# First block's attention with buffers and PSUM banks of its own for each of its four pairs of heads

## The diff under test

All four pairs of the first block get q, k and v buffers of their own (36 KB per partition, in the room in which weight pieces 14 and later are put afterwards; the pieces are placed from the other end for that), loads without waits, and two PSUM banks of their own each, which take the scores, then the transposed probabilities, then the output in turn. The subtraction of the maximum moves from VectorE to GpSimd in this block. TensorE issues all four scores first; after each pair's transposes it works the first MLP tile's matmuls for the pair before, and the first three parts of the second tile ahead of the last output product. Weight piece 0 is loaded and split before the first exponential, pieces 1 and 2 between the pairs, and pieces 3 to 5 after them (before: 0 to 3 between the pairs, 4 and 5 after). The next block's first q, k and v are loaded without waits, and the order of the later loads differs.

```diff
--- before.py
+++ after.py
...
-FIRST_LOADS = [("qk", 2), ("pieces", 3), ("qk", 3), ("v", 1), ("masks", 0), ("v", 2), ("pieces", 4), ("v", 3),
-               ("pieces", 6), ("qk", 4), ("pieces", 8), ("v", 4), ("pieces", 14), ("qk", 5), ("pieces", 16),
-               ("v", 5), ("pieces", 22), ("qk", 6), ("pieces", 24), ("v", 6), ("pieces", 30), ("qk", 7),
-               ("pieces", N1), ("v", 7)]
+FIRST_LOADS = [("pieces", 12), ("qk", 5), ("pieces", 16), ("v", 5), ("pieces", 22), ("qk", 6), ("pieces", 24),
+               ("v", 6), ("pieces", 30), ("qk", 7), ("pieces", N1), ("v", 7)]
...
+        first = ExitStack()
+        with first:
+            first_q = sb("first_q", [P, NPAIR, TB], F32, first)
+            first_k = sb("first_k", [P, NPAIR, NG * GK], F32, first)
+            first_v = sb("first_v", [GK, NPAIR, 2, NG, HD], F32, first)
+        w_lo = sb("w_lo", [P, N1, PIECE], F32R)
         w_hi = sb("w_hi", [P, N1, PIECE], F32R)
-        w_lo = sb("w_lo", [P, N1, PIECE], F32R)
         stage = sb("stage", [P, STAGES, PIECE], F32)
...
+        def q_of(n):
+            return q_sb[:, :] if n >= NPAIR else first_q[:, n, :]
+        def k_of(n):
+            return k_sb[:, :] if n >= NPAIR else first_k[:, n, :]
+        def v_of(n):
+            return v_sb[:, :, :, :] if n >= NPAIR else first_v[:, n, :, :, :]
         def piece(which, n):
...
             main, extra = (w_hi, w_hi_extra) if which == "hi" else (w_lo, w_lo_extra)
-            return main[:, at, :] if at < N1 else extra[:, at - N1, :]
+            return main[:, N1 - 1 - at, :] if at < N1 else extra[:, at - N1, :]
...
-        first_s_ps, first_t_ps = [ps[:, 2:4, :], ps[:, 4:6, :]], ps[:, 6:8, :]
-        first_o_ps = [ps[:, i, :] for i in (0, 1)]
+        first_ps = [ps[:, i:i + 2, :] for i in (4, 6, 0, 2)]
         out_ps, gate_ps, val_ps = ([ps[:, i, :] for i in banks] for banks in (range(4), (4, 5), (6, 7)))
...
         sb_in = sem("sb_in")
+        first_qk_in = [sem(f"first_qk_in{i}") for i in range(NPAIR)]
+        first_v_in = [sem(f"first_v_in{i}") for i in range(NPAIR)]
         qk_in = sem("qk_in")
...
         def _(sp):
+            def first_qk(pair):
+                sp.dma_start(first_q[:, pair, :], q_t[0, pair]).then_inc(first_qk_in[pair], 16)
+                sp.dma_start(first_k[:, pair, :], k_t[0, pair]).then_inc(first_qk_in[pair], 16)
+            def first_v_load(pair):
+                sp.dma_start(first_v[:, pair, :, :, :].rearrange("p a g d -> p (a g d)"),
+                             v_t[0, pair]).then_inc(first_v_in[pair], 16)
             def load_qk(n):
-                if n:
+                if n > NPAIR:
                     sp.wait_ge(scores_ready, n)
...
             def load_v(n):
-                if n:
+                if n > NPAIR:
                     sp.wait_ge(o_ready, n)
...
-            load_qk(0)
+            first_qk(0)
             load_mask(1)
-            load_qk(1)
+            load_piece(0)
+            first_qk(1)
+            first_qk(2)
             sp.dma_start(ident[:, :], ident_in).then_inc(ident_in_sem, 16)
-            load_v(0)
-            at = 0
+            first_v_load(0)
+            first_qk(3)
+            load_piece(1)
+            first_v_load(1)
+            load_piece(2)
+            first_v_load(2)
+            first_v_load(3)
+            load_mask(0)
+            sp.dma_start(sb_col[:, :], s_b).then_inc(sb_in, 16)
+            load_qk(NPAIR)
+            load_v(NPAIR)
+            at = 3
             for what, n in FIRST_LOADS:
...
                     load_v(n)
-                elif what == "pieces":
+                else:
                     for i in range(at, n):
...
                     at = n
-                else:
-                    load_mask(0)
-                    sp.dma_start(sb_col[:, :], s_b).then_inc(sb_in, 16)
             for n in range(2 * NPAIR, NB * NPAIR):
...
-            for pair in range(NPAIR):
+            def first_subtract(pair):
+                pool.wait_ge(max_ready, pair + 1)
+                scores = s_of(0, pair).rearrange("p (g k) -> p g k", k=GK)
+                nc.gpsimd.tensor_tensor(scores, scores,
+                                        row_max[:, pair % 2, :].unsqueeze(2).to_broadcast([P, 2 * NPACK, GK]),
+                                        ALU.subtract).then_inc(shifted, 1)
+            def first_normalise(pair):
                 pool.wait_ge(sum_ready, 3 * pair + 3)
...
                                         ALU.mult).then_inc(first_probs_ready, 1)
-                split_weight(pair)
-            for n in range(NPAIR, N1):
+            split_weight(0)
+            first_subtract(0)
+            first_subtract(1)
+            for pair in range(NPAIR):
+                first_normalise(pair)
+                if pair + 2 < NPAIR:
+                    first_subtract(pair + 2)
+                    split_weight(pair + 1)
+            for n in range(NPAIR - 1, N1):
                 split_weight(n)
...
-                pe.wait_ge(qk_in, 32 * (n + 1))
+                if n < NPAIR:
+                    pe.wait_ge(first_qk_in[n], 32)
+                else:
+                    pe.wait_ge(qk_in, 32 * (n - NPAIR + 1))
                 for pack in range(NPACK):
...
                                 banks[half * GQ:(half + 1) * GQ, head, pack * GK:(pack + 1) * GK],
-                                q_sb[head * HD:(head + 1) * HD, g * GQ:(g + 1) * GQ],
-                                k_sb[head * HD:(head + 1) * HD, g * GK:(g + 1) * GK],
+                                q_of(n)[head * HD:(head + 1) * HD, g * GQ:(g + 1) * GQ],
+                                k_of(n)[head * HD:(head + 1) * HD, g * GK:(g + 1) * GK],
                                 start=True, stop=True)
...
                 pe.wait_ge(pt_taken, n + 1)
-                pe.wait_ge(v_in, 16 * (n + 1))
+                if n < NPAIR:
+                    pe.wait_ge(first_v_in[n], 16)
+                else:
+                    pe.wait_ge(v_in, 16 * (n - NPAIR + 1))
                 for g in range(NG):
...
                         last = nc.tensor.matmul(bank[head * HD:(head + 1) * HD, g * GQ:(g + 1) * GQ],
-                                                v_sb[:, head, g, :], pt_sb[:, head, g * GQ:(g + 1) * GQ],
+                                                v_of(n)[:, head, g, :], pt_sb[:, head, g * GQ:(g + 1) * GQ],
                                                 start=True, stop=True)
                 last.then_inc(o_ready, 1)
+            def product_part(bank, n, k):
+                hi, lo = (piece(w, n)[:, k * P:(k + 1) * P] for w in ("hi", "lo"))
+                nc.tensor.matmul(bank, hi, x_hi[:, k, :], start=(k == 0), stop=False)
+                nc.tensor.matmul(bank, hi, x_lo[:, k, :], start=False, stop=False)
+                return nc.tensor.matmul(bank, lo, x_hi[:, k, :], start=False, stop=(k == DK - 1))
...
                         x_parts_ready(k)
-                    hi, lo = (piece(w, n)[:, k * P:(k + 1) * P] for w in ("hi", "lo"))
-                    nc.tensor.matmul(bank, hi, x_hi[:, k, :], start=(k == 0), stop=False)
-                    nc.tensor.matmul(bank, hi, x_lo[:, k, :], start=False, stop=False)
-                    last = nc.tensor.matmul(bank, lo, x_hi[:, k, :], start=False, stop=(k == DK - 1))
+                    last = product_part(bank, n, k)
                 return last
...
                     if f == 0:
-                        if not later(t):
-                            pe.wait_ge(x_ready, DK)
                         pe.wait_ge(y_free, DK * t + d + 1)
...
                 for f in range(NF1):
-                    h_tile(t, f)
+                    if later(t) or f >= 2:
+                        h_tile(t, f)
                     if with_attention and f in S_STEP:
...
-            scores(0, first_s_ps[0])
-            scores(1, first_s_ps[1])
+            def first_tile(f, k):
+                pe.wait_ge(w_ready, 2 * f + 1)
+                pe.wait_ge(x_ready, k + 1)
+                last = product_part(h_ps[f], 2 * f, k)
+                if k == DK - 1:
+                    last.then_inc(h_ready, 1)
             for pair in range(NPAIR):
-                if pair + 2 < NPAIR:
-                    pe.wait_ge(scores_taken, pair + 1)
-                    scores(pair + 2, first_s_ps[pair % 2])
-                if pair == 0:
-                    pe.wait_ge(ident_in_sem, 16)
-                else:
-                    pe.wait_ge(pt_taken, pair)
-                transposes(pair, first_t_ps)
-                if pair >= 2:
-                    pe.wait_ge(x_ready, pair - 1)
-                outputs(pair, first_o_ps[pair % 2])
+                scores(pair, first_ps[pair])
+            pe.wait_ge(ident_in_sem, 16)
+            transposes(0, first_ps[0])
+            outputs(0, first_ps[0][:, 0, :])
+            for pair in range(1, NPAIR):
+                transposes(pair, first_ps[pair])
+                first_tile(0, pair - 1)
```

(44 more changed lines are left out.)

## The computation

```python
def _attn_ref(q, k, v, mem_k, mem_v):        # chunk 32, 16 to the left, 8 to the right, 8 memory tokens
    for c in range(nc):
        q_c = q[:, :, c_start:c_end]
        k_full = np.concatenate([mem_k, k[:, :, l_start:r_end]], axis=2)
        v_full = np.concatenate([mem_v, v[:, :, l_start:r_end]], axis=2)
        scores = scale * np.matmul(q_c, k_full.transpose(0, 1, 3, 2))
        scores = scores - np.max(scores, axis=-1, keepdims=True)
        a = np.exp(scores)
        a = a / (np.sum(a, axis=-1, keepdims=True) + 1e-09)
        out[:, :, c_start:c_end] = np.matmul(a, v_full)

def _moe_ref(x, w_in, w_out, s, b):           # 512 -> 2048 -> 512
    r = np.maximum(x @ w_in, 0.0)
    return (s * (r * r) + b) @ w_out

def _moe2_ref(x, w_gate, w_val, w_out):       # 512 -> 1536 -> 512
    g = x @ w_gate
    return (g * (1.0 / (1.0 + np.exp(-g))) * (x @ w_val)) @ w_out
```

## Baseline

| what | value |
|---|---|
| time, median of 3 | 1242.37 us (1242.04 to 1242.61) |
| the profiled execution | 1241.99 us, its span 1240.2 us |
| TensorE busy | 1203.9 us, 97% of the span |
| VectorE, ScalarE, GpSimd busy | 438.3, 407.2, 55.8 us |
| granted TensorE clock, mean | 0.999 |
| first MLP matmul starts | 52.88 us |
| scores of a pair, 32 small matmuls | 1.56 us |
| mask add, maximum, subtraction on VectorE | 0.96, 0.95, 0.96 us |
| exponential on ScalarE | 0.84 us |
| transposes, copy of them, output product | 1.92, 1.01, 1.98 us |
| weight piece: cast, difference | 0.60, 1.26 us |

### Its profile

The page is one execution under the profiler, slowest core; times in us unless marked ns, Lnnn a source line. Parts: engine busy times, 40 slices in busy tenths (PEclk is TensorE's granted clock), DMA queues, the critical chain, the costliest instruction groups (busy, mean ns, idle before and its releaser), DMA issues.

```text
span 1240.2 us, 15740 instructions
## 1 busy us (share of the span) xinstructions
PE 1203.9 (97%) x6624; PEld 987.1 (80%) x6624; DVE 438.3 (35%) x656; ACT 407.2 (33%) x666; POOL 55.8 (4%) x40
## 2 busy tenths in 40 slices
PE   3699999999999999999999999999999999999998
PEld 2578888888888888888888888888888888888887
DVE  3364444343443345343444232223223223222222
ACT  1355543453454344445552122112113112112111
POOL 0455200000000000000000000000000000000000
PEclk9999999999999999999999999999999999999999
DMA  4344221121111121113331001001001001000000
GB/s 151 111 122 132 79 90 35 34 82 47 45 68 38 45 71 54 34 43 133 102 118 62 1 6 62 1 1 68 1 1 69 1 1 68 1 1 34 1 1 34
DMA packets 24980, 63.33 MB, mean 51 GB/s; under 512 B 2768, under 2 KB 3152, under 8 KB 23376
## 3 DMA queue, kind: packets, MB, share of 16 engines
q1 hardware_dynamic: 21408, 50.80, 12.9%
q10 hardware_dynamic: 3504, 11.54, 2.4%
HBM read 49.74 MB, written 12.58 MB: 50 GB/s over the span
## 4 chain that ended last, share of the span: by engine, by line
PE 96%; DMA 1%; DVE 1%; POOL 1%; ACT 1%; issue 0%; SPq 0%; DVEq 0%; ACTq 0%
PE ps L320 18%; PE ps L322 17%; PE ps L321 17%; PE ps L341 8%; PE ps L342 7%; PE ps L343 7%; PE ps L377 5%; PE ps L375 5%; PE ps L376 5%; PE ps L310 2%; PE ps L301 2%; PE ps L288 2%; DMA k_sb<-k_t 1%; ACT pt_sb L431 0%; POOL w_lo L266 0%; POOL y_sb L272 0%
## 5 line engine op out<-in xcount | busy, mean ns | idle before, releaser
L320 PE MATMUL ps<-x_hi,w_hi 128*128 128x512 f32 x888 | 349.4, 393 | 0.0
L322 PE MATMUL ps<-x_hi,w_lo 128*128 128x512 f32 x888 | 346.6, 390 | 0.0
L321 PE MATMUL ps<-x_lo,w_hi 128*128 128x512 f32 x888 | 346.3, 390 | 0.0
L322 PEld LDWEIGHTS ps<-x_hi,w_lo 128*128 128x128 f32 x888 | 167.1, 188 | 35.4
L320 PEld LDWEIGHTS ps<-x_hi,w_hi 128*128 128x128 f32 x888 | 167.2, 188 | 34.8
L321 PEld LDWEIGHTS ps<-x_lo,w_hi 128*128 128x128 f32 x888 | 167.4, 189 | 34.5
L341 PE MATMUL ps<-hid_hi,w_hi 128*128 128x512 f32 x384 | 154.1, 401 | 0.0
L342 PE MATMUL ps<-hid_lo,w_hi 128*128 128x512 f32 x384 | 150.7, 392 | 0.0
L343 PE MATMUL ps<-hid_hi,w_lo 128*128 128x512 f32 x384 | 150.5, 392 | 0.0
L659 DVE TENSOR_TENSOR hid<-ps,act_a 128x512 f32<-128x512 f32 x72 | 49.8, 692 | 263.9 <-ACT act_a L512 263.9
L512 ACT ACTIVATE act_a<-ps 128x512 f32<-128x512 f32 x72 | 43.0, 597 | 242.6 <-PE ps L322 242.6
(11 more groups left out here) (70 smaller groups left out, 1022.2 us busy)
## 6 DMA issues: line engine op xcount, KB each, us to landing
stage<-w SPq DMA_DIRECT2D x68, 256.0 KB, 2.7
k_sb<-k_t SPq DMA_DIRECT2D x24, 384.0 KB, 3.3
v_sb<-v_t SPq DMA_DIRECT2D x24, 384.0 KB, 3.5
q_sb<-q_t SPq DMA_DIRECT2D x24, 256.0 KB, 2.7
x_scratch<-y_sb ACTq DMA_DIRECT2D x6, 1024.0 KB, 3.9
x_raw<-x_scratch SPq DMA_DIRECT2D x6, 1024.0 KB, 4.8
out<-y_sb ACTq DMA_DIRECT2D x5, 1024.0 KB, 4.3
out<-y_sb SPq DMA_DIRECT2D x4, 256.0 KB, 2.1
```

The costliest lines, as they stand in the source:

```text
L320: nc.tensor.matmul(bank, hi, x_hi[:, k, :], start=(k == 0), stop=False)
L321: nc.tensor.matmul(bank, hi, x_lo[:, k, :], start=False, stop=False)
L322: last = nc.tensor.matmul(bank, lo, x_hi[:, k, :], start=False, stop=(k == DK - 1))
```

## Forecast, written ahead of the run

TensorE, 97% busy, was taken to bound nearly the whole kernel, leaving only the first 75 us: first ReLU 12 to 16 us earlier, less half a microsecond, 1242.4 - 13.4 = 1229.0 us, range 1224.5 to 1235.0.

## Timing with the edit

The kernel now needs 1.2% less time.

| | before | after |
|---|---|---|
| time, median | 1242.2 us | 1226.89 us (1225.77 to 1228.21, 4 runs) |
| ratio, 95% interval | | 0.9879 [0.9862, 0.9896] |
| profiled execution, span | 1241.99, 1240.2 us | 1226.77, 1225.0 us |

The account below looks back on a forecast made before the run.

Parts of the forecast that it names:

- all of it happens before 75 us: Whole kernel: TensorE is full after 80 us, so the change can act only in the first 75 us, on one serial chain.
- all q/k loads could land by 13 us: First block's start: with own buffers, all four q/k loads landed by about 13 us, at 238 GB/s.
- The transposes: First block's attention: the four pairs' transposes at 14, 21.5, 29 and 34 us.
- The spacing: Between pairs' transposes: weight difference 1.26, multiply 1.47, subtract as much, table copy 1.0, exponential 0.84, weight cast 0.6 us.
- The last output product: End of the first block's attention: at about 39 to 41 us, against 50.97 us before.
- The sum: Whole kernel's time: 1242.4 - 13.4 = 1229.0 us, with the first ReLU 12 to 16 us earlier.
- half a microsecond: Chain behind the first ReLU: taken off the gain because weight pieces 6 and 7 are loaded later relative to it.
- the start of the sum: Time of the kernel before, from which the gain was subtracted: 1242.4 us.
- the twelve first-tile matmuls: Gap ahead of the last output product: twelve matmuls of the first tiles fill it, at 0.43 us each; six remain.
- all behind the first ReLU shifts as a whole: From first ReLU to the output product at 72.75 us: same chain of ScalarE, GpSimd and stage loads, shifting as a whole.
- the second tile's early matmuls make no difference there: Behind the first ReLU: second tile's matmuls, done early, buy nothing more; TensorE only waits longer.
- The strongest way to the other side: First block: GpSimd, sharing with VectorE, takes twice its time per operation; no gain left, 1243 us or more; slower 0.03.

## Review

### Why the prediction was right, and which step missed

**The main cause.** The kernel went from 1242.2 to 1226.89 us because the first block's attention, which stands alone ahead of the first MLP, ended earlier: its last output product starts at 38.9 us instead of 51.0, and the first ReLU stands at 42.9 us instead of 57.9, 15.0 us earlier. The next block's second scores start at 65.9 us instead of 81.1, 15.2 us earlier, as much as the span fell in the end (1240.2 to 1225.0 us), so all of the gain is made before that.

**What of the change did it.** Three parts, by kernels that add them in turn. Buffers of their own for q, k and v with the new order of loads, and the engines' old order, brought 4.2 us (1237.19 us beside 1241.39). The place of the fourth pair's scores on TensorE, ahead of the first transposes instead of behind the first output product, brought 4.0 us more (1233.22 us), and the second transposes then came 7.1 us after the first instead of 12.0. The other 6.3 us are between that kernel and the changed one. Its trace, of its fastest execution, is 5.4 us longer than that of the changed kernel, and its first ReLU 5.0 us later. Of these, 2.7 us are the first transposes (18.0 to 15.3 us): the first pair's sum on VectorE no longer stands behind the second pair's subtraction and the third pair's mask add (11.69 us instead of 13.42), and its reciprocal no longer behind the third pair's maximum and subtraction (13.38 instead of 16.13). Nearly all of this is the order and not the engine of the subtraction: with the subtraction back on VectorE in the new order, that pair's multiply started at 14.03 us, against 13.67 and 16.41. Another 1.3 us are the third to the fourth transposes (6.39 to 5.06): weight piece 0 is split early, so no weight difference stands between the last two multiplies on GpSimd, and the fourth transposes run right behind TensorE's third output product. From the fourth transposes to the ReLU it is 0.8 us less, and 0.2 us are in the other two distances. These were read in the traces, not tried one by one, and the PSUM banks of their own were not put back alone either. Each part alone looks small because the waits hide one another: with the new order, q/k loads in turn cost 7.9 us (1234.75 us), while with the old order taking their turns away had brought 4.2.

**The two parts that gave nothing measurable.** With the subtraction back on VectorE the kernel took 1227.65 us, and without the early first tiles 1228.2 us; both ratios to the kernel before overlap that of the changed kernel. The early matmuls ran only in part in idle time: the last output product starts 1.7 us later behind them, and the ReLU comes 0.4 us earlier.

**The prediction, step by step.** That all of it happens before 75 us, in a serial chain of loads and scores: right. That all q/k loads could land by 13 us: the last scores started at 13.4 us. The transposes were forecast at 14, 21.5, 29 and 34 us and came at 15.3, 22.3, 29.4 and 34.4. The spacing was put down to weight difference, multiply, subtraction, copy, exponential and weight cast. In the trace the subtraction is not in that chain, and the transposes themselves, 1.93 us, are; together with the others they make the 7.0 us. So the places were right within 1.3 us, and the list of what sets them was right but for these two. The fourth transposes were set by TensorE itself: the third ones, three first-tile matmuls and the third output product stand ahead of them. The last output product was forecast at 39 to 41 us and came at 38.9.

**The terms that were mis-sized.** 1229.0 missed 1226.89 by 2.1 us. The sum put the first ReLU 13.9 us earlier, the middle of 12 to 16, and took half a microsecond off again for two weight pieces that are loaded later. The ReLU came 15.0 us earlier, and nothing of the half microsecond was lost: these are 1.1 and 0.5 of the 2.1 us. Another 0.2 is the start of the sum, 1242.4 instead of 1242.2, and 0.3 lies between the ReLU's 15.0 and the medians' 15.3. The 1.1 us come from the stretch between the fourth transposes and the last output product, 6 us in the forecast (34 to 40) and 4.5 in the trace (34.4 to 38.9). I had put the twelve first-tile matmuls ahead of that output product at 0.43 us each, 5.2 us. They ran from 36.0 to 38.9 us, 2.9 us, about 0.24 us each.

**That all behind the first ReLU shifts as a whole**, and that the second tile's early matmuls make no difference there, was right in sum and not in its parts, and for the sum that was luck. From the ReLU to the next block's first output product the kernel before took 14.8 us, the changed one 16.2. The difference arises at once. The next block's first mask add started 1.0 us behind the ReLU before and 2.9 us after, because the second tile's last three matmuls (1.4 us) now stand ahead of that block's scores, and these scores took 1.46 us instead of 0.89. They are, in the kernel before and in the changed one:

```profile
57.83 0.89 PE L288 MATMUL ps<-k_sb,q_sb 64*64 64x96 f32 x32
```

```profile
44.10 1.46 PE L338 MATMUL ps<-k_sb,q_sb 64*64 64x96 f32 x32
```

About 0.5 us came back on VectorE, whose next instruction took 0.98 us instead of 1.53. With both first tiles behind the last output product, and the second of them behind those scores, it was 14.9 us from the ReLU to the next block's first output product again, and that product came at 58.16 us instead of 59.14. So the early tiles gained 0.4 us at the ReLU and cost 1.0 us at this output product.

Why this did not show in the time, the granted clock tells. In each trace TensorE has one stretch near there with a granted clock of 0.50 (1.2 GHz). The columns are the stretch, us, busy of PE, PEld, DVE, ACT and POOL, PEclk, DMA share, GB/s. First the kernel before, then the changed one, then the one with both tiles behind the last output product:

```profile
54.00:56.00 2.00, 2.00 (x6) 1.56 (x5) 0.30 (x1) 0.61 (x2) 1.83 (x2) 1.00 0.34 123
75.00:77.00 2.00, 2.00 (x6) 1.58 (x5) 0.84 (x1) 0.88 (x2) 2.00 (x2) 0.50 0.60 200
```

```profile
36.00:39.00 3.00, 3.00 (x14) 2.23 (x16) 0.00 (x0) 0.86 (x1) 0.00 (x0) 1.00 0.00 0
42.00:45.00 3.00, 3.00 (x30) 2.07 (x32) 0.00 (x0) 1.49 (x3) 3.00 (x3) 0.50 0.30 89
```

```profile
60.00:62.00 2.00, 2.00 (x5) 1.56 (x6) 0.69 (x1) 1.51 (x3) 2.00 (x2) 0.50 0.11 40
```

In the kernel before, the slow stretch lies behind the next block's first output product (72.75 us), where TensorE is the limit; in the changed kernel it lies ahead of it (59.14 us), on the second tile's last matmuls and the scores, and the matmuls behind the product stand 0.23 us apart instead of 0.43. Two terms of 1.4 to 1.6 us thus cancel: the output product gained 13.6 us, and the 1.6 us up to 15.2 came back behind it. The kernel with both tiles behind bears this out: its slow stretch lies behind the output product again (58.16 us), and the scores after it came at 66.43 us, 0.5 us later than in the changed kernel (65.89), although the product had come 1.0 us earlier. Each slow stretch follows a pause of TensorE (70.8 to 72.8 us, 40.1 to 41.6 us, 56.2 to 58.2 us), but the pause from 57.1 to 59.1 us in the changed kernel was followed by none; what decides it is not shown here.

The half microsecond taken off for weight pieces 6 and 7 is seen as waits of ScalarE of 1.20 and 0.81 us for their loads. The chain of waits does not pass through them, and the 15.2 us already gained at 65.9 us leave no such loss; it was not tried by itself.

**The strongest way to the other side**, GpSimd at twice its time with nothing left of the gain, did not come: its subtractions took 1.47 us each, like its multiplies.

### What to carry to other kernels

Where several items share a buffer at the start, look for two waits, not one: the load that waits for the buffer, and the instruction that stands in an engine's order behind a slower chain although its data is there. Freeing one shows the other; here the first gave 4.2 us, the second 4.0 us more on top of it, and the first put back for q and k into the final kernel took 7.9 of the 15.3 us away again. The second was not put back there. Matmuls moved into idle time are worth only what they take off the chain that ends last, and ahead of an instruction of that chain they cost as much.

### What the runs showed of the hardware that I had not expected

A tiny VectorE instruction was stretched by GpSimd. Adding the constant to the 128x8 sums took 0.16 to 0.17 us in the kernel before; for the first block's four pairs in the kernel after it took 0.68 to 0.86 us, and each time it ended with a GpSimd instruction that had started earlier (twice a subtraction, twice a weight difference), here the subtraction that runs from 11.85 to 13.32 us:

```profile
11.85 1.47 POOL L304 TENSOR_TENSOR y_sb<-y_sb,row_max 128x768 f32<-128x768 f32 x1 [1.90 <-DVE row_max L618]
12.67 0.68 DVE L632 TENSOR_SCALAR row_sum<-row_sum 128x8 f32<-128x8 f32 x1
```

With the subtraction on VectorE the same instruction took 0.17 us at 13.55 us, where GpSimd stood idle until 14.03. The page "SBUF — State Buffer" of the Trainium skill, section "Who interferes with whom", says that a `tensor_scalar` whose operands meet the conditions can enter a mode that uses the port pair shared with GpSimd, and that the later one then blocks until the first is done. The trace agrees: the end, at 13.35 us, is 0.03 us behind GpSimd's. The mask adds and the reductions beside it kept their 0.9 to 0.96 us.

The twelve matmuls after 36.0 us stood 0.23 us apart, and the first MLP matmuls of the kernel before 0.43 us apart until 57 us, though the granted clock is listed as 1.00 in both stretches (the first row of the kernel before and of the changed one, above). So the distance between matmuls, not the clock column alone, tells what they cost.
